# Splitting matrix products at the low part of a fresh operand, and moving the last roundings of z

**Trace summary.** How to read it: one execution, slowest core, us unless ns; L and a number is a source line. 1 busy time by engine, 2 the same in 40 slices (tenths; PEclk the granted TensorE clock), 3 DMA queues, 4 the chain that set the end, 5 groups by cost and what they waited for, 6 DMA issues and landing times.

```text
span 734.5 us, 13281 instructions
## 1 busy us (share of the span) xinstructions
PE 676.7 (92%) x5120; PEld 652.1 (89%) x5120; DVE 402.2 (55%) x698; ACT 223.5 (30%) x418; POOL 155.7 (21%) x135
## 2 busy tenths in 40 slices
PE   2675799999999999999999999999899999999996
PEld 1564699999999999889999999999899999999996
DVE  5896154583345575225467232131676776776874
ACT  1442122332222232122323122121343443443542
POOL 2565213132211323012115113433100000000000
PEclk9955799999999999999999999999999999999999
DMA  4676111230132121051222027211102203100101
GB/s 119 215 175 159 25 29 49 66 98 2 66 98 65 45 85 36 2 153 33 66 66 77 1 94 279 80 65 43 65 1 86 109 0 129 65 1 1 65 1 64
DMA packets 51026, 52.82 MB, mean 72 GB/s; under 512 B 4272, under 2 KB 46512, under 8 KB 50960
## 3 DMA queue, kind: packets, MB, share of 16 engines
q1 hardware_dynamic: 50048, 48.78, 21.8%
q0 software_dynamic: 912, 3.16, 1.4%
HBM read 37.76 MB, written 14.16 MB: 71 GB/s over the span
## 4 chain that ended last, share of the span: by engine, by line
PE 81%; DVE 11%; issue 3%; ACT 2%; POOL 2%; DMA 1%; DVEq 0%; SPq 0%; ACTq 0%; POOLq 0%
PE bank L443 71%; PE bank L470 3%; PE bank L492 3%; DVE conv_acc L1001 2%; DVE p_sb L813 2%; PE bank L499 1%; PE bank L481 1%; DVE first L803 1%; PE bank L459 1%; PE bank L528 1%; DVE attn L839 1%; DVE inv_p L820 1%; DMA v_nat<-in_v_rows 1%; DVE g_l L985 1%; POOL k_raw L371 1%
## 5 line engine op out<-in xcount | busy, mean ns | idle before, releaser
L938 DVE SCALAR_TENSOR_TENSOR h_l<-bank,h_h 128x384 fp32r<-128x384 f32 x96 | 53.2, 556 | 167.5 <-ACT h_h L730 167.5
L730 ACT ACTIVATE h_h<-bank 128x384 fp32r<-128x384 f32 x96 | 47.2, 491 | 241.1 <-PE bank L443 241.1
L443 PE MATMUL bank<-h_h,w_ch_h 128*128 128x384 f32 x288 | 101.2, 351 | 0.6 <-DVE h_l L938 0.3
L443 PE MATMUL bank<-h_h,w_ch_l 128*128 128x384 f32 x288 | 96.7, 336 | 0.0
L443 PE MATMUL bank<-h_l,w_ch_h 128*128 128x384 f32 x288 | 96.6, 335 | 0.0
L443 PE MATMUL bank<-u_h,w_ch_l 128*128 128x384 f32 x288 | 96.5, 335 | 0.0
L443 PE MATMUL bank<-u_l,w_ch_h 128*128 128x384 f32 x288 | 96.3, 335 | 0.0
L443 PE MATMUL bank<-u_h,w_ch_h 128*128 128x384 f32 x288 | 96.3, 335 | 0.0
L371 POOL TENSOR_TENSOR k_raw<-k_raw,inv_p 128x512 f32<-128x512 f32 x24 | 30.8, 1282 | 221.7 <-DVE inv_p L820 221.7
L443 PE MATMUL bank<-w_out_h,g_h 128*128 128x384 f32 x192 | 65.5, 341 | 6.8 <-DVE g_l L985 6.8
L1001 DVE SCALAR_TENSOR_TENSOR conv_acc<-h_sb,conv_sb,conv_acc 128x768 f32<-128x768 f32 x64 | 65.8, 1029 | 2.2
(11 more groups left out here) (110 smaller groups left out, 1220.6 us busy)
## 6 DMA issues: line engine op xcount, KB each, us to landing
f_raw<-in_f_t SPq DMA_DIRECT2D x48, 96.0 KB, 2.6
k_raw<-in_k_t SPq DMA_DIRECT2D x48, 96.0 KB, 2.5
q_raw<-in_q_t SPq DMA_DIRECT2D x48, 96.0 KB, 2.5
v_nat<-in_v_rows SPq DMA_DIRECT2D x24, 192.0 KB, 2.7
stage<-in_moe_w_ch SPq DMA_DIRECT2D x6, 768.0 KB, 4.7
z_scratch_h<-stage SPq DMA_DIRECT2D x24, 192.0 KB, 1.9
z_scratch_l<-z_out SPq DMA_DIRECT2D x24, 192.0 KB, 1.9
z_h<-z_scratch_h SPq DMA_DIRECT2D x4, 1152.0 KB, 5.5
```

Of the source, the lines that this page charges most:

```text
L443: mm = pe.matmul(dst, stationary(a), moving(c), start=start and n == 0, stop=stop and n == len(parts_) - 1, **kw)
L730: act.activation(h2_hl[0][n % 2][:, :], mix[3 + n % 2][:, 0:HALF], ACT.Relu).then_inc(h2_hi, 1)
L938: dve.scalar_tensor_tensor(h2_hl[1][n % 2][:, :], mix[3 + n % 2][:, 0:HALF], 0.0, h2_hl[0][n % 2][:, :].bitcast(F32), ALU.max, ALU.subtrac ...
```

**Timings so far.**

| | us |
|---|---|
| median of 3 runs | 737.11 (736.66 to 738.1) |
| profiled execution | 736.35 |
| its span | 734.5 |
| TensorE busy | 676.7 (92%) |
| VectorE busy | 402.2 (55%) |
| ScalarE busy | 223.5 (30%) |
| GpSimd busy | 155.7 (21%) |

**Computes.**

```python
def _attn_ref(q, k, v, f_logit):                # 8 heads of 48
    f = 1.0 / (1.0 + np.exp(-f_logit))
    for t in range(S):
        state = f[:, :, t, :, None] * state + np.einsum('bhd,bhe->bhde', k[:, :, t], v[:, :, t])
        y[:, :, t] = np.einsum('bhd,bhde->bhe', q[:, :, t], state)
...
def _moe_ref(x, w_tok1, w_tok2, w_ch1, w_ch2):  # 768x256, 256x768, 384x1536, 1536x384
    h = np.maximum(x.transpose(0, 2, 1) @ w_tok1, 0.0) @ w_tok2
    u = x + h.transpose(0, 2, 1)
    return u + np.maximum(u @ w_ch1, 0.0) @ w_ch2
...
def _moe2_ref(x, w_in, conv_w, w_out):          # 384x1024, 3x1024, 1024x384
    h = np.maximum(x @ w_in, 0.0)
    gate = 1.0 / (1.0 + np.exp(-conv_out))      # conv_out: h over 3 positions, by conv_w
    return h * gate @ w_out
```

**Change tried.** Products that read a freshly made operand are cut in two. First come the passes that use its high part, behind a wait for the high part alone; then the one pass that uses its low part, behind the wait for that. In `tokens` and `gated_out` the fresh operand is the stationary one, in `channels2` the moving one. In `channels2` and `gated_out` the cut runs through all banks of the step: all high passes of all banks, then one low pass for each bank. Bank-complete signals (`acc_done`, `out_ps`) stay on each bank's last matmul.

On ScalarE, the last three roundings of z (batch 3, second half) move from the end of `mixed` into `gated`: there the second input tile's activations are taken before them and before the first gate.

```diff
 PASSES = ((0, 0), (0, 1), (1, 0))
+TOPS_STATIONARY, LOWS_STATIONARY = ((0, 0), (0, 1)), ((1, 0),)
+TOPS_MOVING, LOWS_MOVING = ((0, 0), (1, 0)), ((0, 1),)
...
-                    wait(pe, h1_lo, TK * (b + 1))
-                    for j in range(TK):
-                        mm = product(dst[:, 0:HALF], lambda a: h1_hl[a][:, j, d * P:(d + 1) * P],
-                                     lambda a: w_tok2_hl[a][:, j, half * HALF:(half + 1) * HALF],
-                                     False, j == TK - 1, skip_group_check=True)
+                    for parts, ready in ((TOPS_STATIONARY, h1_hi), (LOWS_STATIONARY, h1_lo)):
+                        wait(pe, ready, TK * (b + 1))
+                        for j in range(TK):
+                            mm = product(dst[:, 0:HALF], lambda a: h1_hl[a][:, j, d * P:(d + 1) * P],
+                                         lambda a: w_tok2_hl[a][:, j, half * HALF:(half + 1) * HALF],
+                                         False, parts is LOWS_STATIONARY and j == TK - 1, parts, skip_group_check=True)
...
-                wait(pe, h2_lo, NIT * b + n + 1)
+                wait(pe, h2_hi, NIT * b + n + 1)
                 for d in range(KD):
                     if f == 0 and half:
                         wait(pe, z_part, NU * b + d + 1)
+                    product(mix[d][:, 0:HALF], lambda a: w_ch2_hl[a][:, f, d * P:(d + 1) * P],
+                            lambda a: h2_hl[a][n % 2][:, :], f == 0, False, TOPS_MOVING)
+                wait(pe, h2_lo, NIT * b + n + 1)
+                for d in range(KD):
                     mm = product(mix[d][:, 0:HALF], lambda a: w_ch2_hl[a][:, f, d * P:(d + 1) * P],
-                                 lambda a: h2_hl[a][n % 2][:, :], f == 0, f == FC - 1)
+                                 lambda a: h2_hl[a][n % 2][:, :], False, f == FC - 1, LOWS_MOVING)
...
             def gated_out(b, f):
-                wait(pe, g_lo, FF * b + f + 1)
+                wait(pe, g_hi, FF * b + f + 1)
                 for s in range(NCH):
...
+                    product(ACC[s][:, 0:DM], lambda a: g_hl[a][f % RING][:, s * P:(s + 1) * P],
+                            lambda a: w_out_hl[a][:, f, :], f == 0, False, TOPS_STATIONARY)
+                wait(pe, g_lo, FF * b + f + 1)
+                for s in range(NCH):
                     mm = product(ACC[s][:, 0:DM], lambda a: g_hl[a][f % RING][:, s * P:(s + 1) * P],
-                                 lambda a: w_out_hl[a][:, f, :], f == 0, f == FF - 1)
+                                 lambda a: w_out_hl[a][:, f, :], False, f == FF - 1, LOWS_STATIONARY)
...
                 if nxt is not None:
                     settle(nxt)
-                top_of_z(b, 1)
+                    top_of_z(b, 1)
...
+                    if n != 1:
+                        gated_h(b, f)
+                    if n == 0:
+                        gated_h(0, 1)
+                        top_of_z(B - 1, 1)
```

More of the change, by code:

```diff
@@ L750, in _, with gated_h @@
             mixed(B - 1, None)
+            def gated_h(b, f):
+                n = FF * b + f
+                wait(act, g_done, n - 1)
+                for half in range(2):
+                    wait(act, in_ps, 2 * n + half + 1)
+                    act.activation(h_sb[f % 2][:, 1 + half * HALF:1 + (half + 1) * HALF],
+                                   bank[3 + half][:, 0:HALF], ACT.Relu).then_inc(h_done, 1)
             def gated(b):
@@ L755, in gated @@
                     n = FF * b + f
-                    wait(act, g_done, n - 1)
-                    for half in range(2):
-                        wait(act, in_ps, 2 * n + half + 1)
-                        act.activation(h_sb[f % 2][:, 1 + half * HALF:1 + (half + 1) * HALF],
-                                       bank[3 + half][:, 0:HALF], ACT.Relu).then_inc(h_done, 1)
+                    if n != 1:
[3 more added lines that the diff above has]
+                        top_of_z(B - 1, 1)
                     if f:
```

**After the run.** Faster: a run takes 0.98% less time than it did.

The changed kernel takes 730.31 us (median of 4 runs, 727.55 to 730.6), the kernel before 736.88 us (median of 4 runs, 735.74 to 738.1). The ratio is 0.9902, with a 95% interval of 0.9873 to 0.9931. The profiled execution took 727.55 us, the lowest of the four, with a span of 725.8.

A forecast was written before the change was run, and what follows sets the result against it. TensorE was taken as the bound where matrix products run, so reordering wins only its waits. The terms 2.4 + 1.2 - 2.1 + 0.3 + 4.3 + 1.0 = 7.1 us gave 730.0 us, range 727.6 to 732.0.

The forecast's parts named there:

- token product, four batches: Token product's start: matmuls on the high part cover the wait for the low part, 0.59 us per batch, 2.4 won.
- short stalls of the second channel product: Third step of the loop over n: six matmuls on the high part cover the wait for h2_l; 1.2 us won.
- half change: Last of twelve steps: first bank completes later, VectorE's chain starts 0.69 us later in three batches; 2.1 us lost.
- first tiles of the last part: Waits for h_sb go, but moved roundings and GpSimd's subtractions delay the first output product's operands; 0.3 us won.
- three batch borders: Output product at each border: twelve matmuls on g_h cover the wait for g_l; 4.3 us won.
- the end: Last output product starts on g_h, full clock stays, then the stores bound; 1.0 us won of TensorE's 2.5.
- matmuls themselves: 480 more bank changes between neighbouring matmuls, at most 1.2 us in all; taken as 0.
- The bound of 1.4 for VectorE undisturbed: First tiles of the last part: upper bound, 1.4 us won if GpSimd did not hold VectorE up.
- More than that: Rival, 728 us: either the half change's price or that of GpSimd's subtractions meeting VectorE is not paid; chance 0.17.
- The clock falls at the end: Rival, 732 us: 14 matmuls of the last product take 0.32 instead of 0.173 us, 2.1 us lost; chance 0.10.
- It does not do what it says: Rival, 735 us: stalls move from a product's start to its middle, the low part still awaited; chance 0.05.
- Slower: Rival, 747 us: each of 152 waits in the middle of a product costs a restart's 0.11 us; chance 0.04.

The follow-up runs named there:

- GpSimd later: Changed kernel, but GpSimd does the last three subtractions of z only after the fourth tile's input products; 728.35 us, ratio 0.9899.
- three edits: Changed kernel, second channel product's last step bank by bank, z's last roundings spread over later tiles, last output product's first three banks first; 725.96 us, later 725.09.

**Why the prediction came true, step by step.**

Forecast was 730.0 us with a range of 727.6 to 732.0; it took 730.31. The terms, against the trace of the changed kernel:

| term | forecast | measured |
|---|---|---|
| token product, four batches | +2.4 | +2.36 |
| short stalls of the second channel product | +1.2 | +1.32 |
| half change | -2.1 | -1.76 |
| first tiles of the last part | +0.3 | +0.30 |
| three batch borders | +4.3 | +4.3 |
| the end | +1.0 | +0.83 |
| matmuls themselves | 0 | 0 |
| sum | 7.1 | 7.4 |

The cuts give 7.44 us; what no term holds, under 0.1 us, are gaps of 0.01 to 0.03 us that went.

**Token product.** From the start of the three transposes to the first matmul behind them it took 1.33 us and takes 0.74 in batches 0 to 2; in the last batch it went from 1.39 to 0.80. That is 0.59 each. 0.25 us of waiting stayed, for the high part, as said.

**Second channel product.** The gaps at the third step are gone. The half change cost 0.58, 0.59 and 0.59 instead of 0.69 each. The start of VectorE's chain did move by 0.7, but the step took the chain as rigid, and its head isn't: the three additions took 1.60 us when banks came 0.52 us apart and take 1.49 now that they come 0.17 apart. This 0.11 is the difference.

**First tiles.** The size is right, and so is the cause: GpSimd's subtractions beside g_sb and the second convolution. In the details g_sb took 1.29 us and the first tap 1.35, and the product started at 527.19, behind 1.63 us for g_h, with 0.99 for g_l ahead of its last six matmuls:

```profile
527.19 0.44 PE L445 MATMUL bank<-w_out_h,g_h 128*128 128x384 f32 x1 [1.63 <-ACT g_h L802]
...
529.56 0.95 DVE L1004 TENSOR_TENSOR g_l<-g_sb,g_h 128x768 fp32r<-128x768 f32 x1
...
530.56 0.62 PE L445 MATMUL bank<-w_out_h,g_l 128*128 128x384 f32 x2 [0.99 <-DVE g_l L1004]
```

The forecast for these two waits was 1.7 and 0.8. What the prediction did not see is that this term belongs to the split, which wins 0.5 alone, and that the move on top of it costs 0.2: that the two add up to 0.3 is in part luck. The bound of 1.4 for VectorE undisturbed was met too: GpSimd later gave 0.30 + 1.08. The Trainium skill (SBUF — State Buffer, SBUF: two separate sides) says that the shared port pair is held for a whole instruction, and the trace agrees: g_sb ended 0.82 us behind the end of the subtraction that it met (alone it takes 0.96) and the tap 0.42 us behind (alone 0.61), so both did most of their work after it. The delays, 0.33 and 0.74 us, go when GpSimd's work is elsewhere.

**Borders.** 1.44 us at each of three. TensorE's time from the fourth input tile to the last output product fell by 5.34 us (191.16 to 185.82), which is these three and the 1.0 us that the last product's wait became shorter. No run undoes this split, or that of the token product, by itself; both terms are read from the timelines, where nothing but these waits went.

**The end.** The clock stayed at its upper level, the banks were complete by 720.97, and the six stores started in 2.82 us. From the last product's first matmul to the end it took 8.26 us instead of 8.08, hence 0.83 instead of 1.0. The first store started 3.22 us behind that matmul (forecast 3.12), and the other hundredth parts of the 0.17 lie in issue and landing.

**The rivals.** "More than that": neither price was avoided. "The clock falls at the end": it did not. "It does not do what it says": only the first output product of the program shows a wait in its middle. "Slower": across the wait for the low part the starts are 0.173 us apart in the 31 output products in which it is met (border rows above). In the other 120 products they are 0.173 to 0.185 apart. The prediction's own sign of being wrong was anything over 0.174, so it was set too tight: distances of 0.185 us stand in the product streams of the kernel before as well. The terms above hold all of the change's time but 0.1 us, which leaves nothing for 152 waits.

**One step was wrong without damage.** The prediction judged the clock at the end by the longest idle stretch that had no lower clock behind it, 1.99 us. The length of the idle stretch alone doesn't decide it, as the section on the hardware shows. At 1.57 us this did no harm.

**What to carry to other kernels.**

When a product must wait for the second part of an operand, give it first what needs only the first part: with met waits at no visible cost, this wins all that the wait for the second part had cost wherever the first passes take longer than the second part needs. But look at who reads the result: regrouping passes across banks completes the first bank later, so do it in steps whose result is still accumulating, and go back to bank by bank (or to small groups of banks) in the step that hands the banks over. And judge such edits by stretches between fixed points of the trace: here these repeat to 0.07 us, where whole times of one kernel moved by 3.4.

**What the runs showed of the hardware.**

**The clock after a pause varies from execution to execution.** At the loop's end TensorE pauses, in "issue", for 1.9 to 2.4 us; the changed kernel alone, in three executions, for 1.88, 1.86 and 2.38. In the six profiled executions with a pause of up to 2.14 us, the 36 matmuls of h1 behind it took 6.41 to 6.73 us. In the seven with 2.17 to 2.38 us, five took 7.75 to 7.90, and two took 6.45 and 6.76. The one with 4.89 us took 8.71. The granted clock stayed at 1.00 behind the pause in the first six and in the two, and fell to 0.50 in all others. Two pauses, of the changed kernel and of the one with three edits:

```profile
311.79 0.41 PE L445 MATMUL bank<-x_h,w_tok_h 128*128 128x384 f32 x1 [1.86 <-issue]
```
```profile
312.13 0.41 PE L445 MATMUL bank<-x_h,w_tok_h 128*128 128x384 f32 x1 [2.17 <-issue]
```

The granted clock behind the second, and then behind the pause of 2.37 us of the kernel before (window, us, busy time of PE, PEld, DVE, ACT and POOL, clock, DMA share, GB/s):

```profile
312.10:313.30 1.20, 1.17 (x7) 1.20 (x8) 0.34 (x1) 0.90 (x2) 1.16 (x2) 1.00 0.19 64
313.40:316.70 3.30, 3.30 (x13) 3.30 (x12) 0.00 (x0) 0.00 (x0) 1.84 (x2) 0.50 0.67 233
```
```profile
312.80:316.20 3.40, 3.24 (x17) 2.94 (x18) 0.13 (x1) 0.69 (x2) 2.94 (x3) 1.00 0.46 158
```

In the one with three edits, matmuls keep their usual 0.17 us for the first 1.1 us and are 0.32 apart from there on. In the kernel before, a pause 0.2 us longer was not followed by the lower clock.

**The clock's rise varies as well.** Behind the scan of batch 0 the token product begins at the lower clock, and the distance of starts falls from 0.32 to 0.17 us after 9 matmuls in one execution of the changed kernel, after 16 in another and after 17 in the third. This alone is 1.0 to 1.2 us of whole time. The Trainium skill (TensorE: Matmul & The Clock Gate, Part 1: The HAM clock gate) says that one kernel starts with different numbers of slow matmuls from run to run; the trace agrees, with these 9, 16 and 17.

**The pause moves with the fetch of instructions.** In the thirteen executions, the 16 KB packet of q8 that ends 1.69 to 1.77 us before TensorE goes on takes 0.96 to 1.45 us itself. Where it took 0.98, the pause was 1.86 and 1.88 us; where it took 1.40 and 1.45, the pause was 2.36 and 2.37. One execution falls out of this, with a packet of 0.96 and a pause of 2.38, so the fetch is not all of it.

**A one-input instruction of VectorE is stretched by GpSimd too.** The first tap, a multiplication by a scalar, took 1.35 us beside GpSimd's last subtraction, and 0.61 when the subtractions came later. The prediction had counted on it for two-input instructions only.

**The last stores.** In two of thirteen profiled executions after the change, SyncE's six last stores started in 3.6 us instead of 2.8, and the end was 1.4 to 1.5 us later. Its cause stays open.
